# Reordering Pool's and VectorE's work within a pair of heads, and another PSUM bank for the gate logits

**Profile.** The page is one execution under the profiler, slowest core; times in us unless marked ns, Lnnn a source line. Parts: engine busy times, 40 slices in busy tenths (PEclk is TensorE's granted clock), DMA queues, the critical chain, the costliest instruction groups (busy, mean ns, idle before and its releaser), DMA issues.

```text
span 855.2 us, 18800 instructions
## 1 busy us (share of the span) xinstructions
PE 792.8 (93%) x6410; PEld 684.7 (80%) x6411; DVE 381.5 (45%) x713; ACT 277.1 (32%) x581; POOL 417.2 (49%) x416
## 2 busy tenths in 40 slices
PE   6787778499999999999999999999999999999995
PEld 5565566378888888888788989889989999998985
DVE  6556664765555455655552333333333242333221
ACT  3444545022233323332234223223223223323221
POOL 6556665179888748784566214214223223223322
PEclk8989998599999999999999999999999999999999
DMA  8757662176776537653442002002002001100000
GB/s 246 208 172 241 205 194 79 36 234 212 208 215 190 172 114 212 202 186 111 137 143 79 1 1 75 1 1 75 1 0 74 0 0 38 36 0 21 17 1 37
DMA packets 49128, 89.24 MB, mean 104 GB/s; under 512 B 7040, under 2 KB 16384, under 8 KB 49088
## 3 DMA queue, kind: packets, MB, share of 16 engines
q10 hardware_dynamic: 23040, 41.95, 16.3%
q1 hardware_dynamic: 22608, 35.37, 13.4%
q0 software_dynamic: 3440, 11.38, 4.1%
HBM read 73.58 MB, written 15.10 MB: 104 GB/s over the span
## 4 chain that ended last, share of the span: by engine, by line
PE 61%; POOL 20%; issue 10%; ACT 4%; DVE 3%; DMA 1%; ACTq 0%; POOLq 0%; DVEq 0%; SPq 0%
POOL wts L512 13%; PE tp L1301 9%; PE tp L1303 9%; PE tp L1302 9%; PE pt L1303 5%; PE pt L1302 5%; PE pt L1301 5%; PE sc L1302 3%; PE sc L1303 3%; PE sc L1301 3%; POOL xg L585 2%; PE xo L1301 2%; PE xo L1303 1%; PE xo L1302 1%; ACT pool_prob L660 1%
## 5 line engine op out<-in xcount | busy, mean ns | idle before, releaser
L620 POOL TENSOR_TENSOR act_s<-act_f,act_s 128x384 fp32r<-128x384 f32 x96 | 97.4, 1018 | 277.0 <-ACT act_s L807 276.9
L512 POOL TENSOR_TENSOR wts<-stage,wts 128x512 fp32r<-128x512 f32 x144 | 184.8, 1302 | 66.0 <-ACT wts L700 65.2
L700 ACT CAST wts<-stage 128x512 fp32r<-128x512 f32 x144 | 88.6, 621 | 196.9 <-DMA stage<-in_moe_w 88.1
L1301 PE MATMUL tp<-x2T,wts 128*128 128x384 f32 x384 | 130.7, 340 | 0.0
L1303 PE MATMUL tp<-x2T,wts 128*128 128x384 f32 x384 | 128.9, 336 | 0.0
L1302 PE MATMUL tp<-x2T,wts 128*128 128x384 f32 x384 | 128.7, 335 | 0.0
L805 ACT ACTIVATE clamped<-clamped,mhalf 128x384 f32<-128x384 f32 x96 | 59.2, 617 | 197.5 <-DVE clamped L1112 197.5
L1112 DVE TENSOR_SCALAR clamped<-tp 128x384 f32<-128x384 f32 x96 | 53.5, 557 | 149.4 <-PE tp L1303 149.4
L1116 DVE SCALAR_TENSOR_TENSOR act_f<-tp,clamped 128x384 f32<-128x384 f32 x96 | 53.5, 557 | 66.3 <-ACT clamped L805 66.3
L1303 PE MATMUL pt<-wts,act_s 128*128 128x512 f32 x192 | 75.3, 392 | 0.0
L1302 PE MATMUL pt<-wts,act_s 128*128 128x512 f32 x192 | 75.1, 391 | 0.0
(11 more groups left out here) (195 smaller groups left out, 1318.1 us busy)
## 6 DMA issues: line engine op xcount, KB each, us to landing
stage<-in_moe_w ACTq DMA_DIRECT2D x128, 256.0 KB, 3.0
qk<-in_qk SPq DMA_DIRECT2D x16, 580.0 KB, 4.5
y_rows<-xg SPq DMA_DIRECT2D x21, 260.0 KB, 3.5
x<-y_rows SPq DMA_DIRECT2D x6, 780.0 KB, 4.5
v<-in_v_groups SPq DMA_DIRECT2D x16, 288.0 KB
x_nat<-xb SPq DMA_DIRECT2D x16, 288.0 KB, 4.6
stage<-in_moe_w_in ACTq DMA_DIRECT2D x16, 256.0 KB, 3.3
stage<-in_moe_w_out ACTq DMA_DIRECT2D x16, 256.0 KB, 2.8
```

The source lines that it names most:

```text
L512: pool.tensor_tensor(wts[:, par, 1, cols], stage[:, n % STG, :], wts[:, par, 0, cols], ALU.subtract).then_inc(lo_done, 1)
L620: pool.tensor_tensor(act_s[f % 4][:, 1, :], act_f[f % 4][:], act_s[f % 4][:, 0, :], ALU.subtract).then_inc(act_lo, 1)
L700: act.copy(wts[:, par, 0, n * CH:(n + 1) * CH], stage[:, n % STG, :]).then_inc(hi_done, 1)
L1301: pe.matmul(o, stationary(0), moving(0), start=start, stop=False)
```

**Timings so far.**

| | before |
|---|---|
| median of 3 runs | 853.0 us |
| profiled execution, its own time | 857.0 us |
| its span | 855.2 us |
| PE busy | 792.8 us (93%) |
| DVE busy | 381.5 us (45%) |
| ACT busy | 277.1 us (32%) |
| POOL busy | 417.2 us (49%) |
| 0 to 172 us: PE, DVE, ACT, POOL busy | 122.77, 105.44, 70.71, 95.72 us |

**Task.**

```python
# 1. attention, B=4, H=8, S=576, D=64: two results are added
q_d, k_d, v_d = (t.reshape(B, H, S // 4, 4, D).mean(axis=3) for t in (q, k, v))
out_up = np.repeat(softmax_attention(q_d, k_d, v_d), 4, axis=2)         # pooled
scores = np.where(np.abs(i - j) < 4, scale * q @ k.T, -1e9)             # local band
x = heads_to_rows(out_up + softmax(scores) @ v)                        # 2304 x 512
# 2. mixture of 8 experts, one per row: D=512, F=1024
logits = x @ w_gate; e = argmax(logits)
y = prob_of(e) * (np.maximum(x @ w1[e], 0) @ w2[e])
# 3. dense layer, 512 -> 2048 -> 512
h = y @ w_in
g = np.where(h >= 1, h, np.where(h <= -1, 0, (h + 1) ** 2 / 4))
out = g @ w_out
```

**Change tried.** On Pool, `first_low` (the lambda `chunks`) moves from the middle of a pair to its end, and both steps of the sum over V go behind the normalizing products and the subtraction of the maximum. On VectorE the local reciprocals go ahead of the copy of the transposed probabilities (`take_local`), and the logits of pair m-1 are taken behind the addition of the pooled result instead of ahead of it. The gate logits are written to the third transpose bank (pt0) instead of a part of the second value bank (xo1), and TensorE's wait for their evacuation moves from `local_values` to `turn_pooled`.

```diff
--- before.py
+++ after.py
@@ -72,7 +72,6 @@
 SPARE = 16
 GW = 32
 LT = S // 3
-LG_AT = 256
 PV_AT = 320
 PER = 4
 REST = {12: (6, 0), 13: (7, 1), 14: (14, 2), 15: (15, 3)}
@@ -247,6 +246,7 @@
 
     tr, pool_sc = tp + pt[0:1], pt[1]
     pool_xo = xo[0][:, PV_AT:PV_AT + G]
+    lg_ps = tr[2]
 
     h_ps, xT_ps, hT_ps, y_ps = tp, sc[0], pt, xo[0]
     h2_ps, o_ps, x2T_ps = tp, [sc[0], pt[0], pt[1]], [sc[1], xo[1]]
@@ -546,15 +546,15 @@
 
         def pair(m, i, k2, left, chunks=None):
             if left >= 1:
-                pool_v(m + 1, (i + 1) % 2, k2, 0)
+                normalize_local(m + 1, (i + 1) % 2)
+                normalize_pooled(m + 1, (i + 1) % 2)
+            if left >= 2:
+                subtract_max(m + 2, i % 2)
+            if left >= 1:
+                for step in range(2):
+                    pool_v(m + 1, (i + 1) % 2, k2, step)
             if chunks is not None:
                 chunks()
-            if left >= 1:
-                normalize_local(m + 1, (i + 1) % 2)
-                normalize_pooled(m + 1, (i + 1) % 2)
-                pool_v(m + 1, (i + 1) % 2, k2, 1)
-            if left >= 2:
-                subtract_max(m + 2, i % 2)
 
         def last_firsts(i):
             for k in AT_ENDS[i]:
@@ -562,11 +562,11 @@
 
         pool.sem_inc(first_lo, STG)
         subtract_max(0, 0)
-        pool_v(0, 0, 0, 0)
         normalize_local(0, 0)
         subtract_max(1, 1)
         normalize_pooled(0, 0)
-        pool_v(0, 0, 0, 1)
+        for step in range(2):
+            pool_v(0, 0, 0, step)
         pair(0, 0, 0, 2)
         with pool.Fori(0, B - 1) as b:
             for i in range(1, 5):
@@ -880,7 +880,7 @@
                                   ALU.add).then_inc(xo_evac, 1)
 
         def take_logits(m, b, j):
-            into, logits = lgT[:, bass.ds(b, 1), :].rearrange("p o n -> p (o n)"), xo[1][0:3 * GW, LG_AT:LG_AT + LT]
+            into, logits = lgT[:, bass.ds(b, 1), :].rearrange("p o n -> p (o n)"), lg_ps[0:3 * GW, 0:LT]
             hold(dve, lgT_full, m + 1)
             if j == 0:
                 dve.tensor_copy(into, logits).then_inc(lgT_taken, 1)
@@ -897,6 +897,7 @@
         def pair(m, i, left, k2, b=None):
             if left >= 1:
                 local_sum(m + 1, (i + 1) % 2)
+                local_reciprocals(m + 1, (i + 1) % 2)
             take_local(m)
             if left == 0:
                 dve.wait_ge(tables_const, 14)
@@ -904,16 +905,15 @@
                 for done in range(B - 1):
                     take_batch(done)
             if left >= 1:
-                local_reciprocals(m + 1, (i + 1) % 2)
                 pooled_reciprocals(m + 1, (i + 1) % 2)
             if left >= 2:
                 band(m + 2, i % 2)
                 pooled_max(m + 2, i % 2)
             if left >= 3:
                 pool_qk(m + 3, (i + 1) % 2, k2)
+            add_pooled(m, i % 2)
             if b is not None:
                 take_logits(m - 1, b, i - 1)
-            add_pooled(m, i % 2)
 
         dve.sem_inc(lgT_taken, 1)
         pool_qk(0, 0, 0)
@@ -1180,6 +1180,7 @@
             for kc in range(2):
                 if kc == 1 and not (isinstance(m, int) and m == 0):
                     pe.wait_ge(pooled_turned, 2 * m)
+                    pe.wait_ge(lgT_taken, m)
                 for c in range(PC):
                     at = (c + 1 - kc) * P
                     e = pe.transpose(tr[1 + kc][0:GH, at:at + P], pool_prob[par][:, c, kc * GH:(kc + 1) * GH], ident[:])
@@ -1190,7 +1191,6 @@
             hold(pe, local_turned, m + 1)
             if not (isinstance(m, int) and m == 0):
                 hold(pe, xo_evac, 2 * m)
-                hold(pe, lgT_taken, m)
             for u in range(NU):
                 if u == NU - 1:
                     hold(pe, pooled_turned, 2 * m + 1)
@@ -1215,7 +1215,7 @@
             hold(pe, xo_evac, 2 * m + 2)
             hold(pe, lgT_taken, m + 1)
             for g in range(3):
-                e = pe.matmul(xo[1][GW * g:GW * g + GW, LG_AT:LG_AT + LT], gate_w[:, j, :], x_cols[par][:, LT * g:LT * g + LT],
+                e = pe.matmul(lg_ps[GW * g:GW * g + GW, 0:LT], gate_w[:, j, :], x_cols[par][:, LT * g:LT * g + LT],
                               start=True, stop=True)
             e.then_inc(lgT_full, 1)
```

**Effect.** Change in run time: -2.8%.

| | before | after |
|---|---|---|
| median | 853.6 us (852.28 to 855.03, 4 runs) | 829.0 us (828.07 to 831.79, 4 runs) |
| ratio, 95% interval | | 0.9717, 0.9687 to 0.9748 |
| profiled execution, its own time | 857.0 us | 828.2 us |
| its span | 855.2 us | 826.3 us |
| 65 to 117 us: PE, DVE, ACT, POOL busy | 39.09, 33.57, 25.66, 33.91 us | 50.37, 43.88, 33.59, 46.56 us |

The profiled execution of before was 3.4 us slower than its median and that of the changed kernel 0.9 us faster, so the two spans differ by 28.9 us, more than the medians do.

A forecast was written before the change was run, and what follows sets the result against it. The prediction took a Pool–ScalarE loop through the chunk to bound attention pairs at 8.56 us; opened, pairs of 6.9 to 7.1 us save 1.5 us in 10 to 11 of 16, 16 us: 837 us, 831 to 848 in 8 of 10 cases.

The forecast's parts named there:

- The loop over Pool and ScalarE: Attention part: Pool, then ScalarE through the chunk's high part, then Pool's low part (1.27 us) set the 8.56 us pair.
- nothing behind the attention part would change: Nothing behind 172 us changes; what the attention part saves, 16 us, lies wholly on the path to the end.
- the logits, now taken behind the addition: Transposes' wait for gate logits might hold pairs more than the chunk: 9.1 us a pair, 861 us; slower by over 0.3%: 0.07.
- the size of a pair after the change: Attention part: 6.9 to 7.1 us a pair instead of 8.56, a gain of 1.5 us in each gaining pair.
- a turn over three engines: Attention pair: VectorE's sum through TensorE and ScalarE's pooled copy to VectorE's logits, about 6.8 us, a close next limit.
- The 6.6 us for TensorE's own work in a pair: Attention part: TensorE's work in a pair without its waits, about 6.6 us by durations, another close next limit.
- how many pairs gain: Attention part: 10 to 11 of the 16 pairs gain 1.5 us each, 16 us; the others, with issue gaps, gain little.
- the loads: Attention part, third limit: about 1.9 MB a pair, 273 GB/s at 6.9 us; some waits likely. Holding pairs at 9.1 us: 861 us.

**Why the gain was larger than predicted.**

**What caused the gain.** Pool subtracted the low part of the weight chunk between ScalarE's high part and its own normalizing products. Each pair therefore had to pass Pool's products, sum and subtraction, ScalarE's exponentials, copies and high part, and Pool's low part one after the other, 8.56 us, while the local product's input had been ready 3.7 us earlier (the reciprocal started at 105.08 us, the product at 108.94). With Pool's order alone changed in the kernel before, it took 829.7 us, against 853.1 before; with the whole change but Pool's old order it took 855.9 us; with the whole change, but in Pool's order only the chunk moved to the end of the pair, 831.9 us. The place of the chunk behind the products and the subtraction is the cause. That the low part comes later costs nothing seen: no engine's wait in that part is put down to it.

**What the prediction had right.** The loop over Pool and ScalarE, and that it would open; that nothing behind the attention part would change (698.1 and 699.8 us from the routing's comparison to the end); that the logits, now taken behind the addition, would not hold the pairs as long as the chunk had done.

**First step that failed: the size of a pair after the change.** I took 6.9 to 7.1 us; the fast pairs took 6.36 us. Behind it stood a turn over three engines, put at 0.8 + 0.7 + 3.6 + 0.5 + 0.85 + 0.35, about 6.8 us: VectorE's sum and reciprocal, its copy of the transposed probabilities, TensorE's transposes of rows with the pooled scores and the values, ScalarE's pooled copy, VectorE's addition, its logits. The path was right, as far as the trace shows, and its terms were too long. In the changed kernel this very turn runs without a gap (start, us, instruction; what stands between these lines is left out):

```profile
85.79 0.52 DVE L857 TENSOR_REDUCE den<-prob 128x9 f32<-128x369 f32 x1
86.48 0.63 DVE L871 COPY turned<-tp 128x512 f32<-128x512 f32 x1
87.26 0.84 PE L1240 MATMUL tp<-ident,x_cols 128*96 128x128 f32 x6
90.82 0.29 ACT L665 ACTIVATE pool_cols<-xo 128x144 f32<-128x144 f32 x1 [1.43 <-PE xo L1210]
91.15 0.82 DVE L877 TENSOR_TENSOR x_cols<-xo,pool_cols 128x320 f32<-128x320 f32 x2
91.89 0.34 DVE L889 TENSOR_TENSOR lgT<-pt,lgT 96x192 f32 x1
92.15 0.53 DVE L857 TENSOR_REDUCE den<-prob 128x9 f32<-128x369 f32 x1
```

Its parts are 0.69, 0.78, 3.56, 0.33, 0.74 and 0.26 us, together 6.36. The forecast laid whole records end to end, while an instruction of VectorE starts up to 0.08 us before the record of the one ahead ends, and it put ScalarE's copy at 0.5 us. The 6.6 us for TensorE's own work in a pair were too much as well: it was busy for 25.07 of 25.51 us over four pairs, 6.27 a pair. The gain of a pair is 2.2 us instead of the 1.5 us forecast; in the same 10 to 11 pairs it gives 23 us instead of 16.

From the rows to the logits this turn is shared by a second one, which goes on from VectorE's logits, over at 92.23 us, through TensorE's new wait for them to the second half of the pooled transposes at 92.38, and over the scores to the rows. The rows' weight load began 0.12 to 0.13 us behind the copy, as in the kernel before (0.12 us), where the rows had waited 1.46 us for the copy; and it began right behind the scores. So the copy and the scores end together, and these runs don't tell which of the two turns sets the pair. With Pool's order alone changed, where TensorE doesn't have this wait, the fast pairs took 6.46 us, so removing it promises little; a kernel without it, all else changed, was not run.

Two runs show how near the other limits lie. TensorE work added beside these turns (the gate matmuls twice, 0.32 us more) lengthened a fast pair by 0.06 us. VectorE work added ahead of the addition (the pooled maximum twice, 0.61 us more) lengthened it by 0.28 us: the addition, which had started 0.03 us behind ScalarE's pooled copy in most pairs, then started 0.33 us behind it, straight after the work ahead of it on VectorE. There VectorE's own list had become the limit.

**Second step that failed: how many pairs gain.** I gave the gain to 10 or 11 of 16 pairs and little to the early ones. In the two profiled executions the first six steps took 58.9 us before (15.83 to 74.71) and 45.6 after (15.61 to 61.21), 2.2 us a pair less, as much as in the later ones (67.7 against 50.9 us over eight, 2.1 us a pair). The early pairs are longer than the later in both kernels, but they too had waited for the chunk: from 16 to 62 us Pool's wait for ScalarE's high part cost 14.3 us in four pairs before, and there is no such wait after. Some of the gain belongs to this one execution of before, which had two early steps over 11 us: its 14 steps give a gain of 30 us, while the medians differ by 24.5. But the whole change with Pool's old order put back, whose profiled execution took its median time, needed 56.7 us for the same six steps, still 11 us more than the changed kernel. TensorE's granted clock isn't the reason: from 10 to 20 us it was 0.65 to 0.66 before and 1.00 after, but with the gate matmuls twice it was 0.63 to 0.68 there too, and these steps took 46.1 us.

**Third: the loads.** I feared that 273 GB/s would hold the pairs up. In the changed kernel's own trace 266 GB/s were moved from 62 to 112 us without a wait for a load. In three other profiled executions pairs of 6.9 to 7.6 us came late in the part, with waits for q, k and V loads: at 254 GB/s with Pool's order alone changed, at 253 with the gate matmuls twice, at 263 with only the chunk moved in Pool's order. With 12% less to load, such pairs were absent and the kernel took 827.0 us; but 829.0 us with all loads is not clearly more. So the loads cost little, and the fast pairs don't feel them: with 12% less to load they still took 6.3 to 6.4 us. That they cause the slow pairs is likely and not shown, and why they would fall behind in some executions and not in others stays open.

**What to carry to other kernels.**

Work that only keeps a pipeline of its own fed (here the split of a later stage's weights) did best at the end of an engine's list in each period, behind everything that another engine waits for; in the middle it tied its own loads and the other engine's half into the loop of the main work. To forecast the next limit after a loop is opened, follow one turn and take its parts from start to start in the timeline, not as whole records laid end to end: here that was 6.36 us against 6.8, and it counts in every pair, the early ones too. An engine that the profile shows 98% busy can still have slack, and doubling a small piece of its work shows it.

**What the hardware showed beyond that.**

VectorE's smallest instruction of the pair, the 128x3 addition on line 865, took 0.11 us in the kernel before and a median of 0.46 us in the changed one. In it, it runs beside Pool's product, and ends as that does:

```profile
86.71 0.81 POOL L528 TENSOR_TENSOR prob<-prob,rden 128x360 f32<-128x360 f32 x1
87.03 0.51 DVE L865 TENSOR_SCALAR pden<-pden 128x3 f32<-128x3 f32 x1
```

Pool's product ends at 87.52 us, the addition at 87.54. In each of the eight fast pairs the two end within 0.05 us of one another. In the kernel before that instruction ran at 105.20 us, when Pool was idle, and took 0.11 us. With Pool's order alone changed it stood ahead of Pool's product and took 0.10 us: it is VectorE's new order, with the local reciprocals ahead of the copy, that lets the product start first. The Trainium skill, "SBUF — State Buffer", section "Who interferes with whom", says that VectorE instructions such as a tensor_scalar in a two-port mode take a port pair that they share with GpSimd, and that the later of the two is blocked until the first is done. The trace agrees, with 0.35 us more a pair. Pool's pooled product then waited 0.3 us a pair for the reciprocal behind that addition (2.5 us over 8 pairs); no run measured what this costs in the end.
